# Reordering ScalarE, GpSimd and TensorE work in slots five to nine of a fused attention and expert kernel

**Profile.** How to read it: one execution, slowest core, us unless ns; L and a number is a source line. 1 busy time by engine, 2 the same in 40 slices (tenths; PEclk the granted TensorE clock), 3 DMA queues, 4 the chain that set the end, 5 groups by cost and what they waited for, 6 DMA issues and landing times.

```text
span 810.5 us, 14410 instructions
## 1 busy us (share of the span) xinstructions
PE 786.0 (97%) x5256; PEld 695.9 (86%) x5256; DVE 570.5 (70%) x1139; ACT 425.8 (53%) x848; POOL 354.4 (44%) x327
## 2 busy tenths in 40 slices
PE   7888899999999999999999999999999999999998
PEld 6676678888888888888999898999899999989997
DVE  7999699999999999998446853563455544364423
ACT  5876767777777777776564522342134322443210
POOL 5876774444445555545343302471136521464100
PEclk8999979999999999999999999999999999999999
DMA  9421468444555575444577001300032002220101
GB/s 325 138 110 70 148 212 286 170 169 170 170 170 169 168 260 167 165 150 168 184 273 234 2 26 53 104 27 1 27 105 78 1 1 78 72 60 1 53 1 65
DMA packets 53765, 97.94 MB, mean 121 GB/s; under 512 B 5696, under 2 KB 28992, under 8 KB 53696
## 3 DMA queue, kind: packets, MB, share of 16 engines
q1 hardware_dynamic: 53552, 96.96, 35.6%
q10 hardware_dynamic: 144, 0.07, 0.0%
HBM read 86.00 MB, written 11.01 MB: 120 GB/s over the span
## 4 chain that ended last, share of the span: by engine, by line
PE 88%; DVE 7%; ACT 2%; issue 2%; POOL 1%; ACTq 0%; POOLq 0%; DVEq 0%
PE ps L765 24%; PE ps L697 21%; PE ps L610 17%; PE ps L595 8%; PE ps L555 5%; PE ps L508 5%; PE ps L524 3%; PE ps L564 2%; DVE m L1135 2%; DVE work L1141 2%; DVE work L1129 1%; DVE m L1122 1%; POOL p_sb L1373 1%; POOL h_sb L1399 1%; PE ps L577 0%
## 5 line engine op out<-in xcount | busy, mean ns | idle before, releaser
L1135 DVE MAX8 m<-work 128x8 f32<-128x576 f32 x216 | 152.5, 748 | 0.0
L697 PE MATMUL ps<-x_hi,w_hi 128*128 128x256 f32 (+1 forms) x448 | 132.7, 296 | 0.8 <-DVE u_sb L1251 0.4
L765 PE MATMUL ps<-w_hi,h_lo 128*128 128x512 f32 x288 | 112.5, 391 | 0.0
L765 PE MATMUL ps<-w_lo,h_hi 128*128 128x512 f32 x288 | 112.4, 390 | 0.0
L765 PE MATMUL ps<-w_hi,h_hi 128*128 128x512 f32 x288 | 112.3, 390 | 0.0
L1373 POOL TENSOR_TENSOR p_sb<-s_sb,p_sb 128x576 f32<-128x576 f32 x72 | 101.4, 1425 | 19.5 <-ACT p_sb L816 19.5
L1141 DVE MATCH_REPLACE8 work<-m,work 128x576 f32<-128x576 f32 x144 | 106.0, 744 | 0.0
L1457 POOL TENSOR_TENSOR u_sb<-u_sb,p_sb 128x256 f32<-128x256 f32 (+1 forms) x32 | 31.6, 987 | 161.0 <-DVE u_sb L1264 161.0
L1271 DVE TENSOR_TENSOR c_sb<-ps,p_sb 128x256 f32<-128x256 f32 (+1 forms) x32 | 14.7, 458 | 117.8 <-PE ps L697 117.8
L697 PEld LDWEIGHTS ps<-x_hi,w_hi 128*128 128x128 f32 x448 | 84.4, 188 | 2.5 <-DVE u_sb L1251 0.6
L962 ACT ACTIVATE h_hi<-c_sb 128x256 fp32r<-128x256 f32 (+1 forms) x32 | 14.2, 444 | 119.4 <-DVE c_sb L1271 119.4
(11 more groups left out here) (140 smaller groups left out, 2038.0 us busy)
## 6 DMA issues: line engine op xcount, KB each, us to landing
wo<-wo_d SPq DMA_DIRECT2D x96, 512.0 KB, 4.8
w_raw<-moe_w_in SPq DMA_DIRECT2D x32, 256.0 KB, 3.2
w_raw<-moe_w_in SPq DMA_DIRECT2D x16, 512.0 KB, 4.9
wo_d<-wo SPq DMA_DIRECT2D x12, 512.0 KB, 3.7
w_raw<-moe_w_a_in SPq DMA_DIRECT2D x4, 768.0 KB, 6.1
w_raw<-moe_w_b_in SPq DMA_DIRECT2D x4, 768.0 KB, 5.4
wo_raw<-moe_w_out_in SPq DMA_DIRECT2D x12, 256.0 KB, 5.5
x_d<-x_out_sb SPq DMA_DIRECT2D x9, 256.0 KB, 2.3
```

Of the source, the lines that this page charges most:

```text
L697: mm = nc.tensor.matmul(ps[:, bank, 0:NH[g]], w, x, start=first and c == n == 0, stop=last and c == HK - 1 and n == 2, skip_group_check=True)
L765: mm = nc.tensor.matmul(ps[:, DOWN_BANKS[j], 0:DM], h[:, f, tok], w[:, f, :], start=m == f == n == 0, stop=m == FM - 1 and f == 1 and n == 2)
L1135: nc.vector.max(m8[:, par, i, 8 * r:8 * r + 8], work[:, i, :]).then_inc(ve_top, 1)
```

**Old kernel.**

| what | value |
|---|---|
| median of 3 runs | 813.24 us (812.86 to 813.86) |
| profiled execution, its own time | 812.45 us |
| its span | 810.5 us |
| TensorE (PE) busy | 786.0 us, 97% |
| VectorE (DVE) busy | 570.5 us, 70% |
| ScalarE (ACT) busy | 425.8 us, 53% |
| GpSimd (POOL) busy | 354.4 us, 44% |
| mean granted TensorE clock | 0.987 |

**Reference program.**

```python
scores = scale * np.matmul(q, k.transpose(0, 1, 3, 2))      # B=2, H=8, S=576, D=64
kth = np.partition(scores, -32, axis=-1)[..., -32:-31]
attn = np.exp(masked(scores, scores >= kth) - rowmax)       # zero outside the 32 largest
attn = attn / (attn.sum(-1, keepdims=True) + 1e-9)
x = attn @ v                                                # as (1152, 512)
x = (x @ w_a) * (x @ w_b) @ w_out                           # d_ff = 1536
p = probs / (probs.sum(-1, keepdims=True) + 1e-9)
out = sum(p[:, e:e+1] * (np.maximum(x @ w1[e], 0) @ w2[e]) for e in range(4))   # F = 1024
```

**Patch.** In slots five to nine of attention, GpSimd subtracts (`push_down`) before its product instead of after it, and in slot five half of the last slice's low part comes ahead. ScalarE masks before it splits the first two chunks of a slot, copies the next pair's first scores after both exponentials instead of before them, turns `x_hi(1)` to behind the masks and chunks, and in slot five copies unit 0's products after the scores. TensorE computes unit 1's second product in slot five behind the transposes instead of ahead of them.

```diff
--- before.py
+++ after.py
@@ -664,9 +664,6 @@
                     pe.wait_ge(ve_xT, m // PR)
                 if m == 1:
                     partial(DK - 1)
-                    pe.wait_ge(po_w, SLICES.index((1, m)) + 1)
-                    pe.wait_ge(ac_b, m)
-                    up(wb_hi, wb_lo, ps_b, m, pe_b)
                 elif m is not None:
                     pe.wait_ge(ac_a, m)
                     up(wa_hi, wa_lo, ps_a, m, pe_a)
@@ -674,7 +671,7 @@
                     y_transpose(finished_tile(n))
                 if pair_of(n) is not None:
                     p_transpose(pair_of(n), scaled_tile(n + 1))
-                if m is not None and m > 1:
+                if m is not None:
                     if m < PR:
                         pe.wait_ge(po_w, SLICES.index((1, m)) + 1 + m // (PR - 1))
                     pe.wait_ge(ac_b, m)
@@ -1024,31 +1021,35 @@
                 first_tile_slot(n)
             for n in range(LAG_AB, LAST + 1):
                 j, ms, u = pair_of(n), units_of(n), turned_unit(n)
-                for g in CHUNKS_IN.get(n, ())[0:2]:
-                    chunk_hi(g)
                 if j is not None:
                     below_top(j, 0)
-                if scaled_tile(n) is not None:
+                if n > 2 * PR + 1 and scaled_tile(n) is not None:
                     x_hi(scaled_tile(n))
                 if j is not None:
                     below_top(j, 1)
                 if n == LAG_AB:
                     x_first(PR - 1)
-                if n + 1 < NP:
+                for g in CHUNKS_IN.get(n, ())[0:2]:
+                    chunk_hi(g)
+                if n == 2 * PR + 1:
+                    x_hi(1)
+                if n > 2 * PR + 1 and n + 1 < NP:
                     scores_out(n + 1, 0)
                 if j is not None:
                     exponentials(j, 0)
                 if finished_tile(n) is not None:
                     y_out(finished_tile(n))
-                if n == LAG_AB:
-                    b_out(0)
-                    a_out(0)
                 if j is not None:
                     exponentials(j, 1)
                     if j % PR == PR - 1:
                         denominators(j)
+                if n <= 2 * PR + 1:
+                    scores_out(n + 1, 0)
                 if n + 1 < NP:
                     scores_out(n + 1, 1)
+                if n == LAG_AB:
+                    b_out(0)
+                    a_out(0)
                 if u is not None:
                     h_out(u)
                 if ms and n > LAG_AB:
@@ -1414,17 +1415,20 @@
                 j, u = pair_of(n), turned_unit(n)
                 if j is not None:
                     limits(j)
-                if product_of(n) is not None:
+                if n > 2 * PR and product_of(n) is not None:
                     product(product_of(n))
+                if n == PR + 1:
+                    last_slice_low(0)
                 if j is not None:
                     push_down(j, 0)
                     if n == PR + 1:
                         x_first_low(PR - 1)
                     push_down(j, 1)
                 if n == PR + 1:
-                    last_slice_low(0)
+                    last_slice_low(1)
                     product(0)
-                    last_slice_low(1)
+                if n <= 2 * PR and product_of(n) is not None:
+                    product(product_of(n))
                 if 2 <= n <= PR:
                     x_first_low(n - 2)
                 for i in LOW_IN.get(n, ()):
```

**Effect.** The edit saved 1.0% of the run time.

| what | before | after |
|---|---|---|
| median | 813.36 us (812.86 to 813.86, 4 runs) | 804.75 us (803.76 to 806.3, 4 runs) |
| ratio after to before | | 0.9896, 95% interval 0.9878 to 0.9913 |
| profiled execution, its span | 812.45, 810.5 us | 803.76, 801.8 us |
| TensorE busy | 786.0 us | 782.3 us |
| VectorE busy | 570.5 us | 570.3 us |

The same instructions run, in another order, and 8.6 us are gone. One part reaches less far than the sentence on the change says: GpSimd's product goes behind the subtractions in slots six to eight only. In slot five it stood there already, and in slot nine it still stands ahead of them, as the diff has it (`n > 2 * PR`). The two stretches of the earlier trace rows answer to the first and third line here: busy time by stretch of the kernel after, with the columns us, PE, PEld, DVE, ACT, POOL (instructions), PEclk, DMA share, GB/s.

A forecast was written before the change was run, and what follows sets the result against it. The prediction took a loop through ScalarE and GpSimd to bound slots five to nine, with neither TensorE nor VectorE full; 6.5 + 1 + 2 - 1.5 = 8.0 us gained gave 805.2 us, range 802.3 to 809.8.

The forecast's parts named there:

- the loop: Slots five to nine, 57 to 118 us: mask, subtract, exponentiate, copy next scores, transpose end last; score copy waits 9.0 us.
- Theory A: Slots six to eight: place of GpSimd's product, waiting for TensorE's transposes, sets loop length; undoing its move gives about 810 us.
- Theory B: Prediction's view: each piece moved out of the loop saves its own duration; undoing the product's move gives 807.8 us.
- 2.2 us in each of slots six to eight: Slots six to eight: two chunk copies (1.16 us) and the product (1.01 us) leave the loop, 6.5 us together.
- 1 us in slot five: Slot five: about 1 us gained, as a product of TensorE no longer precedes the transposes.
- copying the first head's scores after both exponentials costs little: Slots five to nine: costs that head little, as the second head's copy, on which transposes also wait, comes earlier.
- 2 us of lowered clock got back: TensorE's idle 2.8 and 4.6 us came with a lowered clock; getting some of it back gains 2 us.
- 1.5 us taken back where TensorE is full: Slots with both products stay full on TensorE, which takes back about 1.5 us.
- The way to slower: VectorE gets first scores 0.77 us later in five slots, becomes the bound, carries nearly 4 us: 817 us; slower 0.05.

The follow-up runs named there:

- the fourteenth kernel: Changed kernel with first score copy ahead of the exponentials again, next pair's limits and slot eight's turned inverse ahead of the third chunk's work; 804.6 us, ratio 0.9885.

**Why the prediction was right: the total and the loop, though not the shares.**

The forecast was 805.2 us (802.3 to 809.8), and 804.75 us were measured. The direction, the loop and the gain of 8 to 9 us were foreseen; that the total came within 0.5 us is in part luck. A loss that the sum did not have (the late score copies, 1.3 us by the trace and 1.7 us by the medians) was made up by more from slot five and from the clock than it had been given.

**The main cause.** In slots six to eight GpSimd's product of the two up projections waits until TensorE has transposed the previous product, and the softmax subtractions stood behind it in GpSimd's list. TensorE then waited for the exponentials, and what it did behind that wait ran in part at the lowered clock. With only the product moved behind the subtractions the old kernel took 806.49 us instead of 813.54 in the same comparison, 7.05 us of the 8.6. With only that move undone the new kernel took 814.57 us, so the whole gain was lost. That last kernel was the following edit of the changed one:

```diff
-                if n > 2 * PR and product_of(n) is not None:
+                if product_of(n) is not None:
                     product(product_of(n))
 ...
-                if n <= 2 * PR and product_of(n) is not None:
-                    product(product_of(n))
```

> The changed kernel with GpSimd's product ahead of the subtractions again in slots six to eight. Theory A: masks ahead of the chunks are then worth nothing and the loop has nearly its old length: 5 to 6 us more, about 810 us. Theory B: 3 x 1.0 us more, 807.8 us.

Its ratio to before is 1.0 (0.9984 to 1.0015). Its timeline in slot six shows masks that are done early and subtractions that wait all the same:

```profile
67.27 1.43 ACT L813 ACTIVATE p_sb<-s_sb,kbig 128x576 f32<-128x576 f32 x2
...
69.92 1.01 POOL L1400 TENSOR_TENSOR h_sb<-a_sb,b_sb 128x384 f32<-128x384 f32 x1 [4.07 <-PE ps L564]
70.89 2.78 POOL L1374 TENSOR_TENSOR p_sb<-s_sb,p_sb 128x576 f32<-128x576 f32 x2
```

Point by point:

- **That a loop through ScalarE and GpSimd ends last in slots five to nine, and neither TensorE nor VectorE is full: right for slots six to eight.** A reordering on GpSimd alone brought 3.0, 1.4 and 2.2 us there, and ScalarE's wait for the subtractions fell from 9.0 to 4.9 us. At both ends it was not so: before, VectorE was busy for 10.42 of slot five's 10.45 us, and TensorE for all of slot nine's 12.76 us, at a granted clock of 0.78.
- **2.2 us in each of slots six to eight, as the sum of two chunk copies (1.16 us) and a product (1.01 us): right in size, wrong in its parts.** The slots gave 3.5, 1.4 and 2.2 us, with the clock's share in it. The two do not add. Masks ahead of the chunks alone gave nothing (813.25 us), the product alone 7.05 us, both 8.6 us. The chunk copies ran while GpSimd was waiting anyway. The row that said so was in the trace before: the product itself had waited 3.88 us for TensorE's transposes, and what stood behind a wait paid for the wait and not only for the work.
- **1 us in slot five: a little low.** With slot five put back as before the kernel took 806.48 us, 1.7 us more than the full change.
- **That copying the first head's scores after both exponentials costs little, since the second copy comes earlier: the step that failed.** With that copy back in its place the kernel took 803.06 us, 1.7 us less. The later copy did win 0.9 us in slot five, and it lost 2.2 us in slots six, eight and nine. In slot nine the clock fell and VectorE's subtraction had to wait for one on GpSimd (1.65 us instead of 0.69). The product and chunk moves alone (804.9 us) do as well as the whole change: what the whole change adds to them, slot five's part foremost, comes to nothing beside this loss.
- **2 us of lowered clock got back: right in kind, and more than that.** In slot six before, twelve matmuls took 3.10 us behind an idle gap and 2.11 us elsewhere; that is gone. With the same instructions TensorE's busy time fell by 3.4 us over slots six, eight and nine, as their mean granted clocks rose from 0.87, 0.82 and 0.78 to 1.00, 1.00 and 0.86. Behind slot eight's gaps of 1.8 and 1.7 us the clock still falls (mean grant 0.58 over 4 us). With these filled by products of zeros it stayed at 1.00 and the kernel took 803.45 us, 1.3 us less; a part of that came over VectorE, whose subtraction no longer had to wait as long for GpSimd (0.98 us instead of 1.65).
- **1.5 us taken back where TensorE is full, and the rest reaching the end: right in size, half of it in another place.** Slot seven gave 1.4 us instead of 2.2; TensorE and VectorE are both busy for all of its 10.2 us, and which of the two held it is not shown. Behind slot nine TensorE is nearly always busy, and yet 0.8 us of the 9.4 were given back in slot thirteen, and there it is VectorE that had less lead. An extra 2.6 us on VectorE in slot eleven came through in full at slot thirteen, an extra 2.6 us on TensorE only as 1.4 us.
- **The way to slower, VectorE getting its first scores later and carrying it to the end (817 us): a real mechanism, in other slots.** Within slots five to nine VectorE never waited for its scores. With the late copy in all slots the time was 811.99 us, 7.2 us more than with it in five slots; the loss is in the slots in which VectorE also scales a tile.

**What to carry to other kernels.**

In an in-order engine, ask of each instruction on the critical loop what waits stand ahead of it in the list; an independent one that waits for a third engine should go behind it, and work that is moved out from in front of an idle engine brings nothing until that wait is gone. Undoing one part of a change from the full version and doing it alone in the old one gave 9.8 and 7.05 us here for the product, where a sum of durations had 3; and of the four parts that were tried one by one, one cost time. When the bound moves on, look at the engines that take over: which has how much lead, and which two of them meet at the same memory.

**What the runs showed of the hardware.**

- A VectorE subtraction of 128x512 took 0.69 us with GpSimd idle. Where a GpSimd subtraction was running when it began, it ended 0.55 to 0.6 us after the end of that one, in 13 of 14 kernels: 0.69 us when 0.1 us of it was left, 1.37 us when 0.77 us was left, 1.65 us when it had only begun. In the fourteenth kernel, a further reorder that had brought TensorE 1.5 us forward, it lost to the next GpSimd subtraction as well and took 2.24 us; TensorE waited 2.57 us for it, and the 1.5 us were gone.
- TensorE's clock fell behind gaps of under 2 us each (in the changed kernel 1.81 and 1.68 us, then a mean grant of 0.58), and filled gaps kept it up in both kernels that had them. In ten of the fourteen kernels the weighted sum behind slot eight's gaps took 1.96 to 2.40 us instead of 1.31. What exactly tips it the runs do not settle. Two kernels had the same last gap in slot eight, and a gap of 1.02 or 1.01 us ahead of it; first the changed kernel with the score copies back in their old place, then the old kernel with the product and the masks moved and nothing else:

```profile
95.08 0.50 PE L577 MATMUL ps<-invT,pick 32*128 32x128 f32 x8 [1.68 <-ACT invT L864]
95.51 1.31 PE L555 MATMUL ps<-pT,v_sb 128*64 128x128 f32 x20
```

```profile
95.87 0.50 PE L577 MATMUL ps<-invT,pick 32*128 32x128 f32 x8 [1.68 <-ACT invT L867]
96.30 1.96 PE L555 MATMUL ps<-pT,v_sb 128*64 128x128 f32 x20
```

Behind them the same weighted sum took 1.31 us in one and 1.96 us in the other. So a gap that spared the clock in one profiled execution is not shown to be safe.
- The start of the kernel, up to slot four, varied by 2.4 us between profiled executions; differences of 1 us were only readable from a common mark inside the trace.
